# An attention, SiLU and expert-routing chain: the sigmoid by Exp, add and reciprocal in place of Tanh

**Profile.** One profiled execution on the slowest core, in us unless ns is written; L12 is line 12 of the kernel. 1 busy time (PEld: TensorE's weight loads), 2 busy tenths in 40 slices (PEclk: granted clock), 3 DMA queues, 4 the chain that ended last, 5 costly groups with the idle time before them and its releaser, 6 DMA issues.

```text
span 1036.7 us, 18125 instructions
## 1 busy us (share of the span) xinstructions
PE 976.9 (94%) x6148; PEld 843.2 (81%) x6149; DVE 309.1 (30%) x749; ACT 354.7 (34%) x728; POOL 302.2 (29%) x318
## 2 busy tenths in 40 slices
PE   4799999999999999999999999993999999999993
PEld 3688888889888888888888989872888888888872
DVE  4421323223232322332333212542532422222221
ACT  4655433343343343343344223330322322222220
POOL 4667122322322222232332232221222222222211
PEclk9899999999999999999999999986999999999997
DMA  7821021421431312242150011320511111111111
GB/s 265 315 79 61 18 76 54 55 77 50 60 73 43 67 45 77 56 53 77 54 55 16 32 42 61 106 38 21 204 44 52 33 41 41 41 41 41 41 42 31
DMA packets 31257, 69.35 MB, mean 67 GB/s; under 512 B 5343, under 2 KB 9439, under 8 KB 31168
## 3 DMA queue, kind: packets, MB, share of 16 engines
q1 hardware_dynamic: 22064, 48.29, 18.0%
q0 software_dynamic: 5904, 13.57, 4.2%
q10 hardware_dynamic: 3200, 6.34, 2.0%
HBM read 55.43 MB, written 13.02 MB: 66 GB/s over the span
## 4 chain that ended last, share of the span: by engine, by line
PE 88%; DMA 6%; issue 1%; DVE 1%; ACT 1%; POOL 1%; SPq 0%; POOLq 0%; ACTq 0%; DVEq 0%
PE bank L1257 26%; PE bank L1243 25%; PE bank L1454 13%; PE bank L1323 13%; DMA token_lists<-token,slot 3%; PE bank L1228 2%; PE bank L1204 2%; DMA q_in<-q_t 2%; PE bank L1465 2%; PE bank L1288 2%; PE bank L1214 1%; PE bank L1312 1%; PE bank L1271 1%; DVE row_sum L884 0%; ACT q_bd L633 0%
## 5 line engine op out<-in xcount | busy, mean ns | idle before, releaser
L558 POOL TENSOR_TENSOR g_lo<-g_raw,g_hi 128x384 fp32r<-128x384 f32 x128 | 131.3, 1026 | 414.6 <-ACT g_hi L767 403.0
L730 ACT ACTIVATE sig<-bank 128x384 f32<-128x384 f32 x128 | 62.8, 491 | 351.2 <-PE bank L1243 351.1
L900 DVE SCALAR_TENSOR_TENSOR g_raw<-sig,bank 128x384 f32<-128x384 f32 x128 | 70.9, 554 | 365.3 <-ACT sig L730 360.1
L1243 PE MATMUL bank<-x_hi,w_hi 128*128 128x384 f32 x512 | 177.4, 346 | 0.1
L1243 PE MATMUL bank<-x_lo,w_hi 128*128 128x384 f32 x512 | 171.7, 335 | 1.5 <-issue 1.5
L1243 PE MATMUL bank<-x_hi,w_lo 128*128 128x384 f32 x512 | 172.8, 338 | 0.0
L1257 PE MATMUL bank<-w_hi,g_hi 128*128 128x512 f32 x384 | 156.7, 408 | 2.1 <-POOL g_lo L558 2.1
L1257 PE MATMUL bank<-w_hi,g_lo 128*128 128x512 f32 x384 | 151.2, 394 | 0.0
L1257 PE MATMUL bank<-w_lo,g_hi 128*128 128x512 f32 x384 | 150.9, 393 | 0.0
L1243 PEld LDWEIGHTS bank<-x_hi,w_hi 128*128 128x128 f32 x512 | 96.3, 188 | 5.6 <-POOL x_lo L482 0.4
L1243 PEld LDWEIGHTS bank<-x_lo,w_hi 128*128 128x128 f32 x512 | 96.4, 188 | 3.2
(11 more groups left out here) (165 smaller groups left out, 1254.4 us busy)
## 6 DMA issues: line engine op xcount, KB each, us to landing
k_in<-k_ctx SPq DMA_DIRECT2D x32, 384.0 KB, 4.4
v_in<-v_ctx SPq DMA_DIRECT2D x32, 384.0 KB, 3.2
w_raw<-w SPq DMA_DIRECT2D x8, 1024.0 KB, 5.3
token_rows<-y_sb ACTq DMA_DIRECT2D x8, 774.0 KB
q_in<-q_t SPq DMA_DIRECT2D x32, 192.0 KB, 3.2
w_raw<-w_in SPq DMA_DIRECT2D x4, 1024.0 KB, 6.9
w_raw<-w_out SPq DMA_DIRECT2D x4, 1024.0 KB, 8.5
list_id<-token_lists POOLq DMA_DIRECT2D x28, 0.5 KB, 2.3
```

Of the source, the lines that this page charges most:

```text
L558: eng.tensor_tensor(g_lo[:, f % 2, :], g_raw[:, f % 2, :], g_hi[:, f % 2, :].bitcast(F32), ALU.subtract).then_inc(g_split, 1)
L730: eng.activation(sig[:, f % 2, :], h_bank[f % 2][:, 0:BLOCK], ACT.Tanh, scale=0.5)\
L900: eng.scalar_tensor_tensor(out=g, in0=s, scalar=1.0, in1=h_bank[f % 2][:, 0:BLOCK], op0=ALU.add, op1=ALU.mult).then_inc(g_done, 1)
L1243: mm = eng.matmul(h_bank[f % 2][:, 0:BLOCK], a, b, start=(k == 0 and n == 0), stop=(k == KC - 1 and n == 2))
```

**Starting point.**

| | before |
|---|---|
| time, median of 3 runs | 1037.02 us (1035.08 to 1038.32) |
| profiled execution | 1038.32 us, span 1036.7 us |
| TensorE matmul busy | 976.9 us (94%) |
| VectorE busy | 309.1 us (30%) |
| ScalarE busy | 354.7 us (34%) |
| GpSimd busy | 302.2 us (29%) |
| granted TensorE clock, mean | 0.976 of full |
| L1243 and L1257 on the chain that ended last | 25% and 26% |
| L730 (tanh) 128x384, 128 of them | 491 ns each |
| L900 (add and multiply) 128x384, 128 of them | 554 ns each |

**Reference program.**

```python
# 3072 tokens; x is the attention output, 3072 x 512
h = x @ w_in                           # 512 -> 2048
g = h * (1.0 / (1.0 + np.exp(-h)))     # SiLU: the step that is computed differently
x = g @ w_out                          # 2048 -> 512
logits = x @ w_gate + modality_bias[modality_id]
e_idx = np.argmax(logits, axis=1)      # one of 8 experts for each token
gate_w = softmax(logits)[chosen]
out[mask] = gate_w[mask, None] * (np.maximum(x[mask] @ w1[e], 0.0) @ w2[e])
```

**Change tried.** SiLU before used h*sigmoid(h) = 0.5*h*(1+tanh(h/2)): the factor 0.5 was left for the move of y. It is now h/(1+exp(-h)). ScalarE does Exp and then, waiting for its own result, a Copy with a bias of 1; VectorE does a reciprocal in place and, waiting for it, a plain multiply. Each of the 128 chunks thus has one more 128x384 instruction on ScalarE and one more on VectorE. The move of y has no scale any more.

```diff
-        l1_done, e_done = sem("l1_done"), sem("e_done")
+        l1_done, e_done, d_done, r_done = sem("l1_done"), sem("e_done"), sem("d_done"), sem("r_done")
...
-                eng.activation(y_sb[:, t, 0:D], y_bank[t][:, :], ACT.Copy, scale=0.5).then_inc(y_moved, 1)
+                eng.activation(y_sb[:, t, 0:D], y_bank[t][:, :], ACT.Copy).then_inc(y_moved, 1)
...
-                        eng.activation(sig[:, f % 2, :], h_bank[f % 2][:, 0:BLOCK], ACT.Tanh, scale=0.5)\
+                        eng.activation(sig[:, f % 2, :], h_bank[f % 2][:, 0:BLOCK], ACT.Exp, scale=-1.0)\
                            .then_inc(e_done, 1)
+                        eng.wait_ge(e_done, i + 1)
+                        eng.activation(sig[:, f % 2, :], sig[:, f % 2, :], ACT.Copy, bias=1.0).then_inc(d_done, 1)
...
             def silu(i, f):
 
                 s, g = sig[:, f % 2, :], g_raw[:, f % 2, :]
-                eng.wait_ge(e_done, i + 1)
+                eng.wait_ge(d_done, i + 1)
+                eng.reciprocal(s, s).then_inc(r_done, 1)
+                eng.wait_ge(r_done, i + 1)
 
                 need(eng, g_split, i - 1)
...
-                eng.scalar_tensor_tensor(out=g, in0=s, scalar=1.0, in1=h_bank[f % 2][:, 0:BLOCK], op0=ALU.add,
-                                         op1=ALU.mult).then_inc(g_done, 1)
+                eng.tensor_tensor(g, h_bank[f % 2][:, 0:BLOCK], s, ALU.mult).then_inc(g_done, 1)
```

**Outcome.** Change in run time: +0.72%.

| | before | after |
|---|---|---|
| median, same chip as the runs of before | 1037.67 us (4 runs) | 1044.11 us (4 runs), ratio 1.0072 [1.0059, 1.0084] |
| both kernels again, side by side | 1035.33 us (13 runs) | 1043.59 us (4 runs), ratio 1.0080 [1.0058, 1.0102] |

The changed kernel is slower by 0.7 to 0.8%, 6.4 and 8.3 us. The time lies inside the predicted range, 5 us above its likeliest value; "within 0.3%", which had the larger chance (0.56), did not come, and "slower by over 0.3%" (0.40) did.

A forecast was written before the change was run, and what follows sets the result against it. The prediction took TensorE to bound the feed-forward turns, with ordinary slots losing nothing. Adding 2 us for routing slots, last and first turn gave 1037.0 + 2 = 1039.0 us, range 1036.0 to 1048.0 us.

The forecast's parts named there:

- within 0.3%: Whole kernel: the changed time stays within 0.3% of the time before; chance 0.56.
- slower by over 0.3%: Whole kernel: the change makes it slower by more than 0.3%; chance 0.40.
- TensorE bounds the feed-forward, and only lost slack counts.: Feed-forward turns: TensorE busy 498 of 500 us, so added work costs time only where it uses up first-to-second-product slack.
- The price of the reciprocal, forecast at 2.0 us: VectorE, each chunk: 384 elements at 4.7 ns each, from a slope of three more elements costing 14 ns.
- "After that only ScalarE's added 0.6 us moves the high part": Ordinary slot: 2.6 us added before g fits into 5.4 us; then 0.6 us against the low part's 2.6 us slack.
- The slots with routing work, the last turn and the first turn, together 2 us: Routing slots, last turn (VectorE splits expert weights) and first turn (ScalarE rounds weights) may lose 2 us together.
- The way to the other side, about 1050 us with a reciprocal of 3.2 us or more: Four routing slots of each turn: VectorE falls behind, TensorE stands 1 to 2 us per turn; not excluded.

**Why the prediction was right in its range and too low in its centre.**

**The main cause.** The reciprocal takes 2.55 us for a chunk (128x384), so VectorE needs 3.1 us for what took 0.55 us, and this is too slow for the first and the last feed-forward turn. With a reciprocal added alone the kernel lost 4.3 us (ratio 1.0045). With the change in the first turn alone it took 1037.10 us against 1033.54 us, in the last turn alone 1036.85 us: 3.6 and 3.3 us more, each within about 1.3 us. The whole change was not run on the chip of these runs; it cost 6.4 and 8.3 us in its two measurements. ScalarE's added instruction is the second cause: alone it made the kernel 3.0 us slower (ratio 1.0027). The intervals of the two parts overlap, and their order rests on the traces: the last turn's result was ready 5.0 us later than in the kernel before with the reciprocal alone, and 2.2 us later with ScalarE's instruction alone.

**TensorE bounds the feed-forward, and only lost slack counts.** Right. VectorE's busy time rose by 326 us and ScalarE's by 67 us, and the time by 6 to 8 us. In the middle turns the reciprocal cost next to nothing: with it alone, the six turns from the first to the seventh y move (ScalarE's move of a turn's result, right after the turn's last product) took 486.66 us, against 486.80 us in the kernel before and 486.4 us in untouched turns on the same chip.

**The price of the reciprocal, forecast at 2.0 us.** This term was mis-sized; it measured 2.55 us. The forecast took the slope from two groups of 3 and 6 elements, 4.7 ns an element. From 296 to 384 elements the slope is (2551 - 2002) / 88 = 6.2 ns, and from 6 to 384 elements (2551 - 191) / 378 = 6.2 ns as well. The Trainium skill's "Vector Engine (DVE) Microarchitecture Reference", section 3.2, says that the reciprocal is a chain of iterated divides that takes up the whole pipeline, which is in keeping with an instruction 4.6 times as long as the multiply of the same shape (2551 against 557 ns). The missing 0.55 us mattered more than its size: with the reciprocal cut to 296 columns (2.00 us) and all other work in place, the loss was 3.2 us, and with the whole one, on the same chip, 8.3 us.

**"After that only ScalarE's added 0.6 us moves the high part", with 2.6 us of slack: an ordinary slot loses nothing.** The 0.6 us was right (0.525 us and a short wait), and so was the ordinary slot. The step that failed is taking the slack from one slot for all; with ScalarE's instruction alone the same six turns took 488.51 us, 1.7 us more than before. The slot at the border of two turns has hardly any: there ScalarE does the exponential of the softmax and two moves of q between the sigmoid and the high part. This is the border of turns 2 and 3 in the timeline before, with the three instructions of ScalarE ahead of g_hi (the two moves of q are one row):

```profile
195.24 0.52 ACT L640 ACTIVATE prob<-prob 128x384 f32<-128x384 f32 x1
...
195.65 1.06 ACT L633 ACTIVATE q_bd<-q_in 64x384 f32<-64x384 f32 x2
...
196.73 0.53 ACT L767 ACTIVATE g_hi<-g_raw 128x384 fp32r<-128x384 f32 x1
...
197.41 1.01 POOL L558 TENSOR_TENSOR g_lo<-g_raw,g_hi 128x384 fp32r<-128x384 f32 x1 [4.58 <-ACT g_hi L767]
```

```profile
198.75 0.39 PE L1257 MATMUL bank<-w_hi,g_hi 128*128 128x512 f32 x1
```

The low part is ready at 198.42 us and its matmul starts at 198.75 us: 0.3 us of slack. In the kernel after, TensorE starts right when the low part is done (201.69 + 1.00 = 202.69 us). The matmul ahead had started at 202.30 us, and one follows another there every 0.17 us, so this one is late by some 0.3 us:

```profile
201.69 1.00 POOL L558 TENSOR_TENSOR g_lo<-g_raw,g_hi 128x384 fp32r<-128x384 f32 x1 [4.60 <-ACT g_hi L769]
...
202.75 0.50 PE L1260 MATMUL bank<-w_hi,g_hi 128*128 128x512 f32 x1
```

The same is seen at the four borders after it, late by 0.1 to 0.2 us each. The first matmul behind such a gap also takes 0.50 us instead of 0.39 us, and the two together make the 1.5 us of the middle. The table of waits between 125 and 600 us names no wait for g_lo in either kernel; the loss is seen only in the start times.

**The slots with routing work, the last turn and the first turn, together 2 us.** This term was mis-sized too, and its places were right in part: 3.7 us in the first turn and 2.4 us in the last by the traces, and 1.55 us at the borders, which were not on the list. The routing slots of the middle turns cost nothing. For the first turn the forecast named ScalarE, which rounds the weights there; the runs show VectorE: this turn came 1.9 us late with the reciprocal alone and 0.5 us late with ScalarE's instruction alone. In the last turn VectorE has a piece of the experts' weights to split (0.68 us) beside 3.1 us for the chunk and the routing, and falls behind; this is the kernel after:

```profile
661.29 2.55 DVE L897 RECIPROCAL sig<-sig 128x384 f32<-128x384 f32 x1
663.87 0.56 DVE L904 TENSOR_TENSOR g_raw<-bank,sig 128x384 f32<-128x384 f32 x1
664.34 0.68 DVE L837 TENSOR_TENSOR w_lo<-w_raw,w_hi 128x512 fp32r<-128x512 f32 x1
664.94 2.54 DVE L897 RECIPROCAL sig<-sig 128x384 f32<-128x384 f32 x1
```

No row of VectorE has an idle time before it from there to 682 us, and the last chunk's high part waits 2.61 us for it, then TensorE 1.61 us for the low part:

```profile
682.32 0.53 ACT L769 ACTIVATE g_hi<-g_raw 128x384 fp32r<-128x384 f32 x1 [2.61 <-DVE g_raw L904]
```

```profile
684.39 0.50 PE L1260 MATMUL bank<-w_hi,g_hi 128*128 128x512 f32 x1 [1.61 <-POOL g_lo L558]
```

In the first turn the two banks of h (the first product's result) are the limit at the start. In the kernel before, TensorE began the third chunk's product 3.0 us after the second's and the fourth's 4.6 us after that; a bank is free again only when VectorE's multiply has read it. In the kernel after, TensorE waits 1.5 us for this, the first time here:

```profile
43.84 0.56 DVE L904 TENSOR_TENSOR g_raw<-bank,sig 128x384 f32<-128x384 f32 x1
...
44.55 0.41 PE L1246 MATMUL bank<-x_hi,w_hi 128*128 128x384 f32 x1 [0.98 <-DVE g_raw L904]
```

At the turn's end VectorE comes late to the first softmax of the next turn, ScalarE waits 0.99 us for it with the high part queued behind, and TensorE waits 1.12 us:

```profile
118.30 0.53 ACT L640 ACTIVATE prob<-prob 128x384 f32<-128x384 f32 x1 [0.99 <-DVE prob L876]
...
121.52 0.50 PE L1260 MATMUL bank<-w_hi,g_hi 128*128 128x512 f32 x1 [1.12 <-POOL g_lo L558]
```

**The way to the other side, about 1050 us with a reciprocal of 3.2 us or more.** It named the right risk, a slope from very short instructions, and the true price lay between 2.0 and 3.2 us. Its mechanism, a loss in the routing slots of every turn, was not seen at 2.55 us; 3.2 us was not tried.

**The range.** It ran from 1036.0 to 1048.0 us, wide enough to hold both mis-sized terms: the likeliest value allowed 2 us for all losses, and they came to 6.4 and 8.3 us.

**Open.** Of 7.6 us lost in the turns, 1.3 us came back between the last y move and the experts' rows, and the last stage was 0.8 us longer; in the first pair of traces 5.2 us came back there (40.5 and 35.3 us). The transfers of the token lists lie in this stretch, and no run isolated them. The two parts alone add up to 7.3 us, or 0.72%, and the whole change cost 0.72% and 0.80% elsewhere; whether the parts have a joint effect is not settled.

**What to carry to other kernels.**

Slack in a pipeline of in-order engines is that of its tightest slot: look at the turn's border, its first and its last turn, before a spare instruction is called free. Beside a TensorE-bound stage VectorE took 2.5 us more per chunk in the middle turns for next to nothing, and lost time only where it had other duties or where the pipeline was filling. A reciprocal over a wide tile costs 4.6 times a multiply of the same shape; take its price from two wide shapes, never from two narrow ones.

**What the runs showed of the hardware that was not expected.**

The reciprocal costs 6.2 ns per element of a partition (2002 ns for 296, 2551 ns for 384), and 6.2 ns also from 6 to 384 elements; between 3 and 6 elements it was 14 / 3 = 4.7 ns. The group of 3 thus lies only 5 ns above the line through the others, but carried over 381 elements that made 0.55 us. Whether the first few elements are cheaper is not shown by two groups of different instructions. The plain multiply, which reads one input from a bank of PSUM, took 557 ns for 384; the Trainium skill's "Vector Engine (DVE) Microarchitecture Reference", section 5.2, gives 1.04 ns per column and about 75 ns an instruction, an estimate of 475 ns, so the measured one is longer here. Between 296 and 384 elements the reciprocal's slope is about 6 times the page's 1.04 ns.

The table of waits can hide a loss: 1.5 us in five pieces of 0.2 to 0.4 us stood in no row, since starts moved while the modelled ends of the matmuls still touched.
